# Angle sums and sines moved in an attention schedule, with one ratio buffer in place of two

**Profiler page.** The page is one execution under the profiler, slowest core; times in us unless marked ns, Lnnn a source line. Parts: engine busy times, 40 slices in busy tenths (PEclk is TensorE's granted clock), DMA queues, the critical chain, the costliest instruction groups (busy, mean ns, idle before and its releaser), DMA issues.

```text
span 986.9 us, 17946 instructions
## 1 busy us (share of the span) xinstructions
PE 914.9 (93%) x6799; PEld 812.6 (82%) x6799; DVE 437.1 (44%) x705; ACT 410.1 (42%) x618; POOL 381.4 (39%) x230
## 2 busy tenths in 40 slices
PE   2889999989899799899999999998999999999996
PEld 2579888888788568799999999997898989898986
DVE  4978889899776511522222222222313131313130
ACT  5879887887672322332222322222313131312121
POOL 6647545755654507537347626700010101010101
PEclk9999999999999799999999999999999999999998
DMA  9624452552392265333353535201010102000000
GB/s 242 137 46 93 82 106 57 114 121 58 83 292 92 101 234 179 135 127 110 108 169 105 166 117 187 88 25 49 5 61 1 65 0 65 1 33 1 33 1 33
DMA packets 160152, 91.82 MB, mean 93 GB/s; under 512 B 128576, under 2 KB 152896, under 8 KB 160064
## 3 DMA queue, kind: packets, MB, share of 16 engines
q1 hardware_dynamic: 147344, 67.81, 25.5%
q10 hardware_dynamic: 9648, 13.30, 4.3%
q0 software_dynamic: 3072, 9.49, 2.5%
HBM read 71.77 MB, written 18.81 MB: 92 GB/s over the span
## 4 chain that ended last, share of the span: by engine, by line
PE 75%; DVE 13%; issue 4%; POOL 4%; ACT 3%; ACTq 0%; DVEq 0%; POOLq 0%
PE psum L1937 20%; PE psum L1896 13%; PE psum L1874 13%; PE psum L1949 10%; PE psum L426 7%; PE psum L1779 3%; PE psum L1714 3%; PE psum L1740 2%; DVE arena L1250 2%; PE psum L1751 1%; DVE arena L1201 1%; POOL arena L685 1%; PE psum L1652 1%; PE psum L1732 1%; DVE arena L1215 1%
## 5 line engine op out<-in xcount | busy, mean ns | idle before, releaser
L1937 PE MATMUL psum<-x2t,ring 128*128 128x512 f32 x864 | 197.1, 389 | 0.0
L1937 PEld LDWEIGHTS psum<-x2t,ring 128*128 128x128 f32 x864 | 162.1, 188 | 33.5
L426 PE MATMUL psum<-arena 128*128 128x128 f32 x925 | 128.2, 281 | 29.9 <-DVE arena L1173 19.4
L819 POOL DMA_INDIRECT out_dram<-arena x24 | 23.1, 962 | 319.4 <-ACT arena L1151 315.4
L426 PEld LDWEIGHTS psum<-arena 128*128 128x128 f32 x925 | 108.8, 145 | 44.9 <-POOL arena L653 19.2
L1874 PE MATMUL psum<-ring,f_xt 128*128 x558 | 135.7, 396 | 4.4 <-DVE f_xt L1563 4.4
L1896 PE MATMUL psum<-ring,f_ht 128*128 x744 | 137.1, 339 | 2.0 <-DVE f_ht L1569 2.0
L1896 PEld LDWEIGHTS psum<-ring,f_ht 128*128 128x128 f32 x744 | 128.1, 188 | 2.3 <-issue 2.3
L1604 DVE TENSOR_TENSOR ab_f<-psum,a_sb 128x512 f32<-128x512 f32 x48 | 33.2, 692 | 204.6 <-ACT a_sb L1141 204.6
L1874 PEld LDWEIGHTS psum<-ring,f_xt 128*128 128x128 f32 x558 | 102.6, 188 | 25.6 <-issue 4.9
L1949 PE MATMUL psum<-wfold_half,ab 128*128 128x384 f32 x576 | 102.8, 336 | 0.0
(11 more groups left out here) (180 smaller groups left out, 1346.1 us busy)
## 6 DMA issues: line engine op xcount, KB each, us to landing
stage<-in_moe_w_dram SPq DMA_DIRECT2D x16, 1536.0 KB, 7.2
y_dense<-arena ACTq DMA_DIRECT2D x31, 194.0 KB, 3.4
arena<-x_by_expert ACTq DMA_DIRECT2D x28, 194.0 KB, 2.5
arena<-y_dense SPq DMA_DIRECT2D x24, 194.0 KB, 3.6
arena<-in_a_re_dram SPq DMA_DIRECT2D x24, 192.0 KB, 3.7
arena<-in_a_im_dram SPq DMA_DIRECT2D x24, 192.0 KB, 4.0
arena<-in_q_dram SPq DMA_DIRECT2D x24, 192.0 KB, 2.7
arena<-in_k_dram SPq DMA_DIRECT2D x24, 192.0 KB, 3.4
```

The costliest lines, as they stand in the source:

```text
L426: return nc.tensor.transpose(psum[:, bank, c0:c0 + P], src, ident)
L1937: last = mm(psum[:, bank + j % 2, :], m_half[m][x][:, kc, j * P:(j + 1) * P], x2t[y][:, kc, :], start=(kc == 0 and x + y == 0), stop=(kc = ...
```

**Old kernel.**

| | before |
|---|---|
| median of 3 runs (lowest to highest) | 991.01 us (988.58 to 992.15) |
| profiled execution, time and span | 988.58 us, 986.9 us |
| TensorE busy (matmul) | 914.9 us, 93% |
| VectorE busy | 437.1 us, 44% |
| ScalarE busy | 410.1 us, 42% |
| GpSimd busy | 381.4 us, 39% |
| attention's steady part | about 70 to 310 us of the span |

**Task.**

```python
# attention: q, k, v, a_re, a_im are (B=4, H=8, S=768, D=48)
mag = np.sqrt(a_re * a_re + a_im * a_im)
scale = np.minimum(mag, 0.999) / (mag + 1e-06)
a_re_n, a_im_n = (a_re * scale, a_im * scale)
for t in range(S):
    ar, ai = (a_re_n[:, :, t, :, None], a_im_n[:, :, t, :, None])
    new_re = ar * S_re - ai * S_im
    new_im = ar * S_im + ai * S_re
    kv = np.einsum('bhd,bhe->bhde', k[:, :, t], v[:, :, t])
    S_re, S_im = (new_re + kv, new_im)
    y[:, :, t] = np.einsum('bhd,bhde->bhe', q[:, :, t], S_re)
# experts: x is (3072, 384), E=8 experts of width F=1024, the best one is taken
logits = x @ w_gate
expert_idx = np.argmax(logits, axis=1)
gate_w = softmax(logits)[np.arange(N), expert_idx]
for e in range(E):
    mask = expert_idx == e
    out[mask] = gate_w[mask, None] * (np.maximum(x[mask] @ w1[e], 0.0) @ w2[e])
# dense layer
a = x @ m1
b = x @ m2
return (a * b @ m3) @ m_out
```

**Patch.** The second buffer for the ratio (`s4`) goes: one `s3` and one `s4` serve all units but the second, which has its own pair. The check of the ratio now squares from `s4` into `s3`, so it leaves `s4` as it is and comes before the next unit's seed is written. Several calls move. On GpSimd, `sum_angles` for a unit moves from chunk 0 of the unit before it to chunk 2 of the unit ahead of that, and `ratio_seed` moves behind `turn_q`. On ScalarE, `sines` moves from the end of chunk 2 to the start of chunk 0, `seed` moves from chunk 0 to chunk 1, and `ratio_check` from chunk 1 to chunk 0. On VectorE, `unit_check` moves from chunk 0 to chunk 1 and `ratio` from the end of chunk 1 to chunk 2, ahead of `mask`. No arithmetic is added or taken away.

```diff
--- before.py
+++ after.py
@@ -129,7 +129,7 @@
         stage_at = top[0]
         a_raw = [cols(take(ND), ND) for _ in range(2)]
         n_at = top[0]
-        s1, s2, s3, s4_even = [cols(take(ND), ND) for _ in range(4)]
+        s1, s2, s3, s4 = [cols(take(ND), ND) for _ in range(4)]
         body_at = top[0]
 
         def unit_rows(t):
@@ -144,8 +144,8 @@
         second_at = top[0]
         m2_f[1], w1_f[1], sn_f[1] = [cols(take(NW), NW) for _ in range(3)]
         a_second = [cols(second_at + x * ND, ND) for x in range(2)]
-        s3_second = cols(second_at + 2 * ND, ND)
-        assert second_at + 3 * ND <= top[0]
+        s3_second, s4_second = [cols(second_at + (2 + x) * ND, ND) for x in range(2)]
+        assert second_at + 4 * ND <= top[0]
         half_way = top[0]
         a2_flat = cols(take(NW), NW)
         th_sum = [cols(take(BANK), BANK) for _ in range(3)]
@@ -162,7 +162,6 @@
         late_end = top[0]
         p_end = cols(take(2 * G), 2 * G).rearrange("p (b i g) -> p b i g", b=2, i=K)
         fill_row = cols(take(XW), XW)
-        s4 = [s4_even, cols(take(ND), ND)]
         a2, th, qp, kp = [unit_rows(t) for t in (a2_flat, th_flat, q_flat, k_flat)]
         cp, w1u, sn, cs = [[unit_cols(t) for t in pair] for pair in (m2_f, w1_f, sn_f, cs_f)]
 
@@ -397,7 +396,7 @@
 
         def ratio_of(m):
 
-            return s3_second if m == 1 else s3, s4[m % 2]
+            return (s3_second, s4_second) if m == 1 else (s3, s4)
 
         def prepared(k):
 
@@ -729,8 +728,6 @@
                     tag_rows((k - PICKED - 1) // C)
                 if i == 2 and k >= PICKED + 2 and (k - PICKED - 2) % C == 0:
                     scatter_rows((k - PICKED - 2) // C, 0, K)
-                if i == 1 and n and p < U:
-                    ratio_seed(p)
                 if k == 0:
                     root_prod(0, 0)
                     ratio_seed(1)
@@ -739,16 +736,18 @@
                 elif i == 0 and n < U:
                     for x in range(K):
                         root_prod(n, x)
-                if k < K * U:
-                    turn_q(n, i)
-                if i == 0 and n < U - 1:
-                    sum_angles(n + 1)
                 if i == 0 and k >= PICKED + 3 and (k - PICKED - 3) % C == 0:
                     scatter_rows((k - PICKED - 3) // C, K, C)
+                if 0 <= k < K * U:
+                    turn_q(n, i)
+                if k == 0:
+                    sum_angles(1)
                 if i == 0 and p < U:
                     add_squares(p)
-                if k == 1:
-                    ratio_seed(2)
+                if i == 1 and p < U:
+                    ratio_seed(p)
+                if i == 2 and p < U:
+                    sum_angles(p)
 
             add_squares(0)
             ratio_seed(0)
@@ -836,7 +835,7 @@
 
             def seed(m):
                 if m:
-                    act.wait_ge(ratio_done, m)
+                    act.wait_ge(r_checked, m)
                 t = ratio_of(m)[0]
                 if m == 1:
                     act.wait_ge(a_loaded[1], 16 * 2 * K)
@@ -861,6 +860,8 @@
             def whole_turns(n, i):
                 k0 = chunk_at(n, i)
                 act.wait_ge(phase_done, k0 + 1)
+                if n == 1:
+                    act.wait_ge(r_checked, 2)
                 if n >= 2:
                     act.wait_ge(qt_done, chunk_at(n - 2, i) + 1)
                     act.wait_ge(kt_done, chunk_at(n - 2, i) + 1)
@@ -900,9 +901,9 @@
                 S.activation(p_end[:, n % 2], cp[n % 2][:, :, :, P - 1], ACT.Copy, scale=-1.0).then_inc(pend_done, 1)
 
             def ratio_check(m):
-                act.wait_ge(theta_done, m + 1)
-                t = ratio_of(m)[1]
-                S.activation(t, t, ACT.Square).then_inc(sq_ratio, 1)
+                act.wait_ge(ratio_done, m + 1)
+                t, ratio_m = ratio_of(m)
+                S.activation(t, ratio_m, ACT.Square).then_inc(sq_ratio, 1)
                 act.wait_ge(sq_ratio, m + 1)
                 at = U * G + 2 * U + m
                 S.activation(t, t, ACT.Relu, bias=limit, accum_out=checks[:, at:at + 1]).then_inc(r_checked, 1)
@@ -970,20 +971,15 @@
                     rows_out(k - 2)
                 if i == 0:
                     if 0 < n < U:
+                        sines(n)
                         cosines(n)
                     if n < U:
                         logs()
                     if p < U:
                         squares(p)
-                    if n and p < U:
-                        seed(p)
-                if i == 1:
-                    if n and m < U:
-                        ratio_check(m)
-                    if n == 0:
-                        seed(p)
-                    if p < U:
-                        damp(p)
+                if i == 1 and p < U:
+                    seed(p)
+                    damp(p)
                 if i == 2:
                     if m < U:
                         seed_inv(m)
@@ -1000,10 +996,11 @@
                     rows_t(k - 1)
                     if (k - 1) % C < C - 1:
                         key_rows(k - 1)
-                if k == 0:
-                    ratio_check(1)
-                if i == 0 and n < U:
-                    prod_end(n)
+                if i == 0:
+                    if m < U:
+                        ratio_check(m)
+                    if n < U:
+                        prod_end(n)
                 if i == 1:
                     if k >= PICKED + 1 and (k - PICKED - 1) % C == 0:
                         exp_logits((k - PICKED - 1) // C)
@@ -1011,7 +1008,6 @@
                         seed_inv_log(m)
                 if i == 2 and m < U:
                     turn_abs(m)
-                    sines(m)
 
             logs()
             act.wait_ge(consts, 9)
@@ -1174,8 +1170,9 @@
 
             def unit_check(m):
                 dve.wait_ge(seed_done, 2 * m + 2)
-                if m >= 2:
-                    dve.wait_ge(r_checked, m - 1)
+                if m:
+                    dve.wait_ge(theta_done, m)
+                    dve.wait_ge(r_checked, m)
                 seed_m, ratio_m = ratio_of(m)
                 V.scalar_tensor_tensor(ratio_m, raw_a(m)[0], 1.0, seed_m, ALU.mult, ALU.mult,
                                        accum_out=checks[:, U * G + m:U * G + m + 1]).then_inc(unit_e, 1)
@@ -1372,8 +1369,8 @@
                         ends(a // K)
                 if i == 2 and k >= PICKED + 2 and (k - PICKED - 2) % C == 0:
                     weigh((k - PICKED - 2) // C)
-                if k == 2:
-                    ratio(2)
+                if i == 2 and p < U:
+                    ratio(p)
                 if 1 <= k <= K * U:
                     mask(k - 1)
                 if k >= 2 and (k - 2) % C < C - 1:
@@ -1397,14 +1394,9 @@
                             turn(*divmod(a, K))
                 if i == 0 and k >= PICKED and (k - PICKED) % C == 0:
                     pick((k - PICKED) // C)
-                if i == 0 and n and p < U:
+                if i == 1 and p < U:
                     unit_check(p)
-                if k == 1:
-                    unit_check(2)
-                if i == 1 and p < U:
                     clip(p)
-                    if n:
-                        ratio(p)
                 if i == 2 and m < U:
                     inverse(m)
                 if k == K * U - 2:
```

**Forecast.** It took TensorE, busy 219.87 of 240 us in the attention stage, as the bound, with at most about 20 us to be had. Gains of 11 + 2 + 2 less 3 gave 12 us off 991: 979 us, 8 times in 10 between 971 and 988.

**Outcome.** Run time went up by 0.54%.

| | before | after |
|---|---|---|
| median (lowest to highest), 7 runs each | 991.78 us (988.58 to 995.51) | 996.95 us (994.12 to 1000.34) |
| ratio to before, 95% interval | | 1.0054 (1.0029 to 1.0079) |
| profiled execution, time and span | 988.58 us, 986.9 us | 999.18 us, 997.4 us |
| VectorE busy, 70 to 310 us | 206.80 us | 212.51 us |
| GpSimd busy, 70 to 310 us | 139.78 us | 153.86 us |

The change makes the kernel about half a per cent slower; the forecast was 979 us. The two profiled spans are 10.5 us apart and the medians 5.2 us.

What follows compares the result with a forecast made beforehand.

Steps and rivals of the forecast that it cites:

- The charge against: Third chunk: the mask stands behind the ratio (1.35 us) and GpSimd's product; 0.6 us in each of five units, 3 us lost.
- TensorE has other work there: Third chunk, at the later mask: TensorE has other work, so only 0.6 us a unit is charged.
- The angle sums and the sine: Odd units' first chunk: wait for sums and slow stretch go, 11 us over three units; later sine, 2 us over the stage.
- the slow clock: Phase matmuls after 2.2 us without work: TensorE gets 0.53 of its clock, so they take 3.6 us instead of 1.8.
- The check product away from the first chunk: First chunk, VectorE: it holds up the turn that rank matmuls await, 3.9 us in two places; 2 us gained.
- The strongest way to the other side: VectorE stalls on GpSimd's product before every third mask, TensorE drops to slow clock: 3 us in five units, 995 us; slower 0.06.

**Why the prediction was wrong.**

The main cause of the slowdown: the change puts GpSimd's ratio product, 2.65 us long, which multiplies the imaginary part into the ratio, on top of a VectorE operation that reads two tensors of SBUF (the combination of damping and magnitude, the second operation of `clip`), at a point where VectorE has no time to spare. That operation then takes 3.68 us instead of 1.36 us, in five units: 5 x 2.3 = 11.6 us more on VectorE. With that product cut to its first 128 of 1152 columns, the rest of it left out, and all else as in the changed kernel, the time was 986.72 us, 0.9952 of before, where the whole change gave 996.95 us, 1.0054 of before: a difference of 0.0102, 10.1 us. The third chunks, where the stretched operation delays the mask, fell with it from 68.8 to 57.6 us in sum.

The forecast of 979 us was some 18 us too low. About 5 us of that are gains put too high (8.2 us came from sums and sines, where 13 us were forecast), and about 12 us are the rest of the change, put at 1 us (3 us against, 2 us for) and measured at 13.4 us.

Point by point:

- The step that failed is the charge against: 0.6 us in each of five units, 3 us, for the ratio and the product ahead of the third chunk's mask, on the ground that TensorE has other work there. All that the change does beyond the angle sums and the sine costs 1.0054 - 0.9919 = 0.0135, 13.4 us, and 10.1 us of it go with the long product, 2 us a unit. The product was counted as something the ratio waits for. It hardly is; it stretches the operation that runs beside it. The price was in the profile before: the same combination took 3.67 us in its third instance (at 64.13 us, beside the product at 63.50 us) and 1.36 us where the two were apart.
- "TensorE has other work there" failed too. In the second unit's third chunk TensorE was busy for 11.09 of 11.09 us before and 11.64 of 13.37 us after, while VectorE went from 10.61 of 11.09 to 13.27 of 13.37 us. With half a microsecond of room on VectorE, 2.3 us of stretch and the 1.4 us of the check product (VectorE's product that checks the ratio, now just ahead of the combination) could not be hidden.
- The angle sums and the sine. The prediction gave 11 us for TensorE's waits on the sums with the slow clock behind them, three times 3.7 us, and 2 us for the sine. With these two moves alone the kernel took 983.70 us, 8.2 us less than before (ratio 0.9919). The waits vanished as forecast, but the term was too large: the slow clock stood behind the first wait only. There the eight pairs of matmuls ran at 0.53 before and at 1.00 after, and behind the other two, of 2.17 and 2.32 us, they had run at 1.00 all along. The three chunks together became 4.9 us shorter, not 11.
- The check product away from the first chunk. The prediction gave 2 us of the 3.9 us that the rank matmuls (which number the tokens of an expert) waited for the turn behind it. They no longer wait in the changed kernel. But with only sums and sines moved, and the check product in its old place, the wait was already down to 1.1 us, and the two chunks had gone from 15.41 and 13.78 us to 12.30 and 12.46 us; in the changed kernel they take 11.76 us each. So about 1.2 us can belong to the check product. One thing that went with the sums can be read: before, they ran beside VectorE's small operations that pick the expert, one of which (128 x 48 elements) took 1.15 us there and 0.24 us without them. The 1.4 us of the check product now stand at the second chunk's end, where they push the third chunk's mask.
- A move that the prediction does not name: GpSimd's transfers of tokens to their experts now run ahead of the turning of the queries in the first chunk of two units. TensorE's scores wait 2.79 and 2.22 us for the turned queries there, and 2.80 and 2.77 us with the product cut short; with only sums and sines moved these two waits are absent. The two chunks take 13.13 and 13.11 us with the product cut short, against 11.88 and 11.60 us with only sums and sines moved: 2.8 us, about the size of the 3 us that still lie between these two kernels (0.9952 and 0.9919 of before). No run moved the transfers alone, and other chunks differ both ways, so this share is a reading and not shown.
- The strongest way to the other side was named with 995 us, and slower had a chance of 0.06. In time it is near what happened (996.95 us), but its sum does not come out: 3 us in each of five units with the gains gone is 991 + 15 = 1006 us, and 994 us with the gains kept. In kind it is half right: TensorE waits for every third mask, 8.7 us in five places. But VectorE does not stall on a semaphore behind the product, the slow clock plays little part (the granted clock of the stage is 0.99 in both), and the gains did not go: they are there, 8 us, and outweighed. That 995 us is so near is luck.

What was believed on the way and fell: that the ratio's place ahead of the mask is the cost (with the ratio put behind the mask the kernel took 999.40 us), and that holding the product until the combination is through would part the two (997.58 us; the product then met a copy of 12 elements, which took 2.31 us instead of 0.17). Moving the product alone, in the kernel before, cost 1.1 us only (993.19 against 992.11 us). So the meeting alone costs little. In the kernel before, the second and third chunk still had the room that the check product takes up in the changed kernel, and one 3.7 us meeting of the old order went away. That these two are why it cost so little is argued from the timelines; no run added the check product to that kernel.

The Trainium skill, SBUF — State Buffer, sections "Who interferes with whom" and "Summary: rules for kernel authors", says that VectorE and GpSimd share one pair of ports, that a VectorE instruction with two SBUF inputs contends with a GpSimd instruction that reads SBUF, that the one that comes second blocks until the first is through, and that a VectorE instruction with at most one SBUF input outside the two-port modes does not contend. The traces agree: the combination (two SBUF inputs) ended about its own length, 1.22 us, after the product; the turn (one input in PSUM) kept its 0.68 us where it ran beside the held product. The section "Who interferes with whom" also lists `copy` among the operations that can use both ports, and the copy of 12 elements took 2.31 us. One row shows an operation held for longer than one instruction: a clipping of 0.73 us took 4.44 us in the kernel before and ended 0.63 us after the last of three GpSimd operations that ran one behind the other.

**What to carry to other kernels.**

When a call moves on GpSimd or VectorE, write down which operation of the other engine it will now run beside, and look whether both read SBUF: the profile books the blocked time as a longer busy time of the operation, not as a wait, so compare shortest and longest of one line. Go through the diff call by call for every engine: that the transfers run ahead of the turning of the queries is, in the diff, no more than `turn_q` standing lower, and TensorE waits behind them. A clock that fell behind one gap need not have fallen behind the next of the same length, so read it at each before multiplying. A spot that looks free on the pacing engine of the stage as a whole may have no room in that chunk; read idle time chunk by chunk for the engine that would receive the work. And an experiment that parts two operations has to be read in the trace before its time is believed, as the held product shows.

**What the hardware showed that was not expected.**

- A tiny operation can be held as long as a large one: the copy of 128 x 12 elements took 2.31 us beside the 2.65 us product, and ended with it; alone it took 0.17 us. A clipping with one input took 4.44 us in one unit of the kernel before, beside three GpSimd operations in a row, and 0.73 us in its shortest.
- The operation that comes second is held, not slowed in proportion. Beside a product of 3.09 us the combination took 3.67 to 3.68 us in all five altered units and ended 1.21 to 1.22 us after it; with the product cut to 0.91 us, which ended 0.28 us into the combination, it took 1.50 us, and alone 1.36 us.
- A short gap can cost TensorE its clock, and need not. In the kernel before, after 2.17 us without work it was granted 0.53 of its clock, the 1.2 GHz level, for the next 3.6 us, and after 1.94 us without work (at 161.24 us) 0.55; after gaps of 2.17, 1.95 and 2.32 us (at 192.32, 233.78 and 264.11 us) the next matmuls ran at 1.00. What makes the difference no run here shows.
